# Folding a gate matrix into the second feed-forward matrix, with two dense steps moved, in a fused recurrent-attention and expert kernel

### What does this kernel compute?

```python
# attention: for every t, per head
y_t   = r_t @ state
state = state * w_t - outer(state @ a_t, b_t) + outer(v_t, k_t)
x  = y as (3072, 320)
h  = x @ w_in                       # 320 x 2048
x2 = maximum(0.01 * h, h) @ w_out   # 2048 x 320
logits = x2 @ w_gate                # 320 x 8
e   = argmax(logits); gate_w = softmax(logits)[e]
out = gate_w * (relu(x2 @ w1[e]) @ w2[e])
```

### Which lines change?

`w_out` gets eight more columns, which hold `w_out @ w_gate`. They are made once, at the start: TensorE turns `w_out` in eight pieces, ScalarE copies each piece out, TensorE multiplies it by `w_gate`, and ScalarE and VectorE split the result into high and low parts. Every `down` then multiplies 328 columns in place of 320, and the last eight are the logits. `turn_x2`, `x2T_in` and `gate` are gone. `w_in` and `w_out` now land whole in tiles of their own instead of passing through the staging tiles; `w_out` comes first. `lp` shares the memory of `u0`. Besides, `down 5` and `up 7` move from ahead of the second `products` to between the two halves of `scores`, `down 6` stands behind both halves, and `down 7` behind `outputs`.

```diff
 down:
-                        mm = nc.tensor.matmul(ps[:, OO + s, 0:DM], hT[y][:, i % 2, h, s * P:s * P + P],
+                        mm = nc.tensor.matmul(ps[:, OO + s, 0:DM + E], hT[y][:, i % 2, h, s * P:s * P + P],
...
-        def turn_x2(pe, m):
...
-        def gate(pe, m):
...
+        def fold_turn(pe, g):
+            if g % 2 == 0:
+                pe.wait_ge(out_landed[g // 2], 16)
+            if g:
+                pe.wait_ge(fold_out, g)
+            raw_ = raw_out[:, 2 * g:2 * g + 2, 0:DM]
+            for h in range(2):
+                for j in range(2):
+                    nc.tensor.transpose(ps[:, OO, 2 * P * j + h * P:2 * P * j + h * P + P], raw_[:, h, j * P:j * P + P], ident[:])
+                mm = nc.tensor.matmul(ps[halves[h], OO + 1, 0:P], raw_[:, h, 2 * P:DM], ident[:], start=True, stop=True)
+            mm.then_inc(fold_turned, 1)
+
+        def fold(pe, g):
+            pe.wait_ge(fold_out, g + 1)
...
+            for h in range(2):
+                to = ps[:, HH + h, g * E:g * E + E]
+                for j in range(2):
+                    nc.tensor.matmul(to, fT[g % 2][:, 2 * P * j + h * P:2 * P * j + h * P + P], wgate[:, j, :],
+                                     start=(j == 0), stop=False)
+                mm = nc.tensor.matmul(to, fT[g % 2][halves[h], 4 * P:5 * P], wgate[halves[h], 2, :], start=False, stop=True)
+            mm.then_inc(fold_made, 1)
+
+        def fold_in(act, g):
+            act.wait_ge(fold_turned, g + 1)
+            if g >= 2:
+                act.wait_ge(fold_made, g - 1)
+            nc.scalar.copy(fT[g % 2][:, 0:5 * P], two(OO)[:, 0:5 * P]).then_inc(fold_out, 1)
...
         def gate_in_(act, m):
-            act.wait_ge(lg_made, m + 1)
-            nc.scalar.copy(logits[:, m].rearrange("p s e -> p (s e)"),
-                           ps[:, OO + 1, 2 * P:2 * P + 2 * E]).then_inc(lg_out, 1)
+            act.wait_ge(h_used, NS * (m + 1))
+            nc.scalar.copy(logits[:, m], ps[:, OO:OO + 2, DM:DM + E]).then_inc(lg_out, 1)
...
 TensorE:
             turn_r(0, 0)
             turn_r(0, 1)
+            fold_turn(pe, 0)
+            for g in range(1, NS):
+                fold_turn(pe, g)
+                fold(pe, g - 1)
+            fold(pe, NS - 1)
             join_y1(0)
...
                 state(n)
-                if dense:
-                    down(pe, m, 5)
-                    up(pe, m, 7)
                 if more:
                     products(p, 1)
                 scores(n, 0)
                 if dense:
-                    down(pe, m, 6)
+                    down(pe, m, 5)
+                    up(pe, m, 7)
                 scores(n, 1)
                 if dense:
+                    down(pe, m, 6)
+                outputs(n)
+                if dense:
                     down(pe, m, 7)
-                outputs(n)
                 if more:
                     turn_state(n)
                 if n + 2 < NCH:
                     turn_w(n + 2, 0)
-                if dense:
-                    turn_x2(pe, m)
                 if n + 2 < NCH:
                     turn_w(n + 2, 1)
                 turn_x(pe, n)
-                if dense:
-                    gate(pe, m)
...
 ScalarE:
             wa_in(0)
-            load_part(act, 0)
-            load_part(act, 1)
+            act.wait_ge(ld_b, 64)
             load_gate()
-            two_parts(0)
-            two_parts(2)
+            for i in range(NF // OD):
+                load_out(act, i)
             wa_in(1)
             act.wait_ge(init, NINIT)
             bks_in(0)
+            for i in range(5):
+                load_in(act, i)
             gn_in(0)
             r_in(0)
-            two_parts(4)
-            act.wait_ge(init, NINIT)
+            for g in range(0, 5):
+                fold_in(act, g)
             turned_blocks(act, 0)
+            for g in range(5, NS):
+                fold_in(act, g)
+            act.wait_ge(fold_made, NS)
+            nc.scalar.copy(gate_cols(0), folded).then_inc(fold_high, 1)
+            for c in range(NF // FO):
+                part_high(c)
             join_y2(0)
...
 VectorE:
-                if dense:
-                    leaky(dve, m, 7)
                 if more:
                     l_in(p, 1)
                 scores(n, 0)
                 if dense:
+                    leaky(dve, m, 7)
+                scores(n, 1)
+                if dense:
                     low(dve, m, 7)
-                scores(n, 1)
...
 after the last chunk:
             down(pe, last, NS - 2)
             down(pe, last, NS - 1)
-            turn_x2(pe, last)
-            gate(pe, last)
```

More of the change, by code:

```diff
@@ L91, in fused @@
         lw = sb("lw", [P, SUB, SUB])
-        lp = sb("lp", [P, (SUB - 1) * (SUB - 1)])
+        lp = u0[:].rearrange("p i e -> p (i e)")[:, 0:(SUB - 1) * (SUB - 1)]
         mask = sb("cmask", [P, C])
@@ L100, in fused @@
         pm = bk[:].rearrange("p (y o q) t -> p y o q t", y=2, o=2)
-        win = [fb("win_high", [P, 2, F1], F32R), fb("win_low", [P, 2, F1], F32R)]
-        wrest = [fb("wrest_high", [P, F1 // 2], F32R), fb("wrest_low", [P, F1 // 2], F32R)]
-        wout = [fb("wout_high", [P, NF, DM], F32R), fb("wout_low", [P, NF, DM], F32R)]
+        W_TILES = (("win", [P, 2, F1]), ("wrest", [P, F1 // 2]), ("wout", [P, NF, DM + E]))
+        high_tiles = [fb(name + "_high", shape, F32R) for name, shape in W_TILES]
+        with ExitStack() as landing:
+            raw_in, raw_rest, raw_out = [landing.enter_context(nc.sbuf_tensor(name + "_raw", shape, F32, side="right"))
+                                         for name, shape in W_TILES]
+        win, wrest, wout = [[high_, fb(name + "_low", shape, F32R)] for high_, (name, shape) in zip(high_tiles, W_TILES)]
         wgate = fb("wgate", [P, 3, E])
+        with ExitStack() as folding:
+            fT = [folding.enter_context(nc.sbuf_tensor("fT%d" % x, [P, 6 * P], F32, side="right")) for x in range(2)]
         xT = [fb("xT_high", [P, 3, 2 * P], F32R), fb("xT_low", [P, 3, 2 * P], F32R)]
@@ L109, in fused, with place @@
         x2 = fb("x2", [P, 2, DM])
[L111 to L123, removed]
+        FO, OD = 2, 4
+        parts = [("out", f, FO) for f in range(0, NF, FO)]
+        parts += [("in", j, 1024 * h) for j in range(2) for h in range(2)] + [("rest", 0, 0)]
+        def place(c, x):
             kind, i, n = parts[c]
-            stage = stages[0 if c % 2 == 0 else 1 if kind == "in" else 2]
             if kind == "in":
-                return stage, lambda x: win[x][:, i, n:n + 1024]
+                return (*win, raw_in)[x][:, i, n:n + 1024]
             if kind == "rest":
-                return stage, lambda x: wrest[x][:]
-            return (stage[:, 0:n * DM].rearrange("p (f n) -> p f n", n=DM), lambda x: wout[x][:, i:i + n, :])
+                return (*wrest, raw_rest)[x][:]
+            return (*wout, raw_out)[x][:, i:i + n, 0:DM]
         most = fb("most", [P, 1])
@@ L161, in fused @@
         pads, ti_loaded, t_stored = sem("pads"), sem("ti_loaded"), sem("t_stored")
-        w_part = [sem("w_part_even"), sem("w_part_odd"), sem("w_part_even_late"), sem("w_part_odd_late")]
+        out_landed = [sem("out_landed%d" % i) for i in range(NF // OD)]
+        in_landed = [sem("in_landed%d" % i) for i in range(5)]
         gate_in, w_high, w_low = sem("gate_in"), sem("w_high"), sem("w_low")
@@ L166, in fused @@
         h_made, hT_out, h_used = sem("h_made"), sem("hT_out"), sem("h_used")
-        x2_out, x2_stored, x2_turned, x2T_out, lg_made, lg_out = (sem("x2_out"), sem("x2_stored"), sem("x2_turned"),
-                                                                  sem("x2T_out"), sem("lg_made"), sem("lg_out"))
+        x2_out, x2_stored, lg_out = sem("x2_out"), sem("x2_stored"), sem("lg_out")
+        fold_turned, fold_out, fold_made = sem("fold_turned"), sem("fold_out"), sem("fold_made")
+        fold_high, fold_low = sem("fold_high"), sem("fold_low")
         NINIT, NPAD, NZERO = 22, 4, 5
@@ L212, in up @@
             if m == 0 and i == 0:
-                pe.wait_ge(w_low, 5)
+                pe.wait_ge(w_low, len(parts))
             if i == 0:
@@ L232, in down @@
             if i == 0:
-                pe.wait_ge(w_low, len(parts))
                 if m:
                     pe.wait_ge(lg_out, m)
+                else:
+                    pe.wait_ge(fold_low, 1)
             for s in range(2):
@@ new lines, in fold @@
+        def fold(pe, g):
+            pe.wait_ge(fold_out, g + 1)
+            if g == 0:
+                pe.wait_ge(gate_in, 64)
+            for h in range(2):
[5 more added lines that the diff above has]
+            mm.then_inc(fold_made, 1)
@@ L262, in turned_blocks @@
+        def fold_in(act, g):
[3 more added lines that the diff above has]
+            nc.scalar.copy(fT[g % 2][:, 0:5 * P], two(OO)[:, 0:5 * P]).then_inc(fold_out, 1)
+        folded = ps[:, HH:HH + 2, 0:NS * E].rearrange("p h (g e) -> p g h e", e=E)
```

(65 more changed lines are left out.)

### What does the profiler show before the change?

One profiled execution on the slowest core, in us unless ns is written; L12 is line 12 of the kernel. 1 busy time (PEld: TensorE's weight loads), 2 busy tenths in 40 slices (PEclk: granted clock), 3 DMA queues, 4 the chain that ended last, 5 costly groups with the idle time before them and its releaser, 6 DMA issues. The chain is left out here.

```text
span 1207.8 us, 43924 instructions
## 1 busy us (share of the span) xinstructions
PE 1116.9 (92%) x19715; PEld 888.2 (74%) x19715; DVE 687.6 (57%) x1118; ACT 385.8 (32%) x598; POOL 231.6 (19%) x248
## 2 busy tenths in 40 slices
PE   3488999999999999999999999999679999999996
PEld 3477989998989899898989989888654444444443
DVE  5648667666767576676767586533254444444441
ACT  1314233342424243323324242322203333333331
POOL 7334111111102011111111010100011222222221
PEclk8657999999999999999999999999869999999998
DMA  8344323242404133332324040305690110111100
GB/s 139 76 77 90 47 55 52 45 63 42 65 8 82 23 59 47 57 50 53 54 45 62 13 73 6 58 3 223 154 359 19 32 31 31 34 34 34 34 26 5
DMA packets 106160, 74.20 MB, mean 61 GB/s; under 512 B 76590, under 2 KB 95281, under 8 KB 105970
## 3 DMA queue, kind: packets, MB, share of 16 engines
q0 software_dynamic: 11696, 34.42, 15.4%
q1 hardware_dynamic: 90370, 33.87, 11.7%
q10 hardware_dynamic: 3904, 3.06, 1.0%
HBM read 58.73 MB, written 13.24 MB: 60 GB/s over the span
## 5 line engine op out<-in xcount | busy, mean ns | idle before, releaser
L325 DVE SCALAR_TENSOR_TENSOR hraw<-hraw 128x512 f32<-128x512 f32 x96 | 66.3, 691 | 152.3 <-ACT hraw L293 152.3
L293 ACT COPY hraw<-cps 128x512 f32<-128x512 f32 x96 | 56.2, 585 | 276.8 <-PE cps L226 276.8
L1799 PE MATMUL ey_ps<-w,ehT 128*64 x448 | 126.9, 437 | 2.1 <-DVE ew2b L1885 2.1
L239 PE MATMUL cps<-wout_high,hT_high 128*128 128x320 f32 x384 | 128.5, 335 | 0.1
L1801 PE MATMUL ey_ps<-ew2b,ehT 128*64 128x320 f32 x448 | 126.9, 437 | 0.0
L239 PE MATMUL cps<-wout_low,hT_high 128*128 128x320 f32 x384 | 118.6, 309 | 0.4 <-issue 0.4
L239 PE MATMUL cps<-wout_high,hT_low 128*128 128x320 f32 x384 | 118.6, 309 | 0.0
L222 PE MATMUL cps<-xT_high,win_high 128*128 128x256 f32 x384 | 110.9, 289 | 4.5 <-DVE xT_low L1085 2.6
L1799 PEld LDWEIGHTS ey_ps<-w,ehT 128*64 128x64 f32 x448 | 61.9, 138 | 67.9 <-issue 19.6
L222 PE MATMUL cps<-xT_high,win_low 128*128 128x256 f32 x384 | 108.2, 282 | 0.0
L222 PE MATMUL cps<-xT_low,win_high 128*128 128x256 f32 x384 | 108.0, 281 | 0.0
(11 more groups left out here) (239 smaller groups left out, 2440.2 us busy)
## 6 DMA issues: line engine op xcount, KB each, us to landing
w<-in_moe_w SPq DMA_DIRECT2D x8, 1280.0 KB, 14.2
w<-in_moe_w SPq DMA_DIRECT2D x8, 1024.0 KB, 13.4
wa<-in_w POOLq DMA_DIRECT2D x12, 320.0 KB, 7.9
wa<-in_a POOLq DMA_DIRECT2D x12, 320.0 KB, 8.2
bk<-in_b POOLq DMA_DIRECT2D x24, 160.0 KB, 5.0
bk<-in_k POOLq DMA_DIRECT2D x24, 160.0 KB, 5.2
rv<-in_r POOLq DMA_DIRECT2D x24, 160.0 KB, 4.4
rv<-in_v POOLq DMA_DIRECT2D x24, 160.0 KB, 5.2
```

Source lines behind the costliest of these rows:

```text
L239: mm = nc.tensor.matmul(ps[:, OO + s, 0:DM], hT[y][:, i % 2, h, s * P:s * P + P], wout[x][:, 2 * i + h, :], start=(i == 0 and h == 0 and ( ...
L293: nc.scalar.copy(hraw[:, i % 2], ps[:, HH:HH + 2, 0:2 * P]).then_inc(h_raw, 1)
L325: nc.vector.scalar_tensor_tensor(out=hraw[:, i % 2], in0=h, scalar=SLOPE, in1=h, op0=ALU.mult, op1=ALU.max).then_inc(h_leaky, 1)
L1799: nc.tensor.matmul(y_ps[halves[0], s % 2, 0:DM], hT[:, half, f, 0:HT], wt["w2"][:, bass.ds(e, 1), half * 4 + f, :], start=first, stop=last)
```

### What were the times without the change?

| | before |
|---|---|
| time, median of 3 | 1204.42 us (1201.53 to 1205.26) |
| profiled execution: time / span | 1209.56 / 1207.8 us |
| TensorE (PE) busy | 1116.9 us, 92% of the span |
| VectorE / ScalarE / GpSimd busy | 687.6 / 385.8 / 231.6 us |
| stretch 46 to 70 us: PE busy, granted clock | 12.70 us, 0.64 |
| stretch 70 to 112 us: PE busy, granted clock | 34.20 us, 0.66 |
| stretch 112 to 810 us: PE busy, granted clock | 680.80 us, 1.00 |

### Did it help?

Run time went up by 1.3%.

The changed kernel takes 1222.34 us, median of 4 runs (1220.50 to 1223.56), against 1204.84 us of the kernel before: 1.0131 times as long, 95% interval 1.0099 to 1.0164. It is slower; the medians differ by 17.5 us. The two profiled executions differ by 11.9 us (spans 1219.7 and 1207.8), because that of before lies above its own median.

What follows compares the result with a forecast made beforehand. TensorE's instruction stream was taken to set the pace from 112 to 810 us. Gains of 22 us in the chunks and 4 after them, less 11 at the start, made 15 us: 1189 us, between 1178 and 1202.

Steps and rivals of the forecast that it cites:

- the price of the fold: At the start: eight rounds take about 19 us at full clock, end near 68 us and delay the recurrence by 11 us.
- The turn in a round: In each fold round at the start: six turns take about 0.65 us, beside 1.72 us for the gate product.
- The granted clock of 0.64: At the start: the fold takes more than its 19 us at full clock, since the granted clock there is 0.64.
- The prediction's strongest way to the other side: At the start: low-clock fold of 35 us, weight loads hold up block transfers, 28 us lost, about 1207 us; slower had chance 0.1.
- The gain in the chunks: In eleven chunks of the loop: 2.37 us of turn and gate saved, 0.35 us added, net 2.0 each, 22 us.
- The eight columns: In 96 matmuls of each chunk: eight more columns at about 0.45 ns each cost 0.35 us a chunk.
- The moved steps: In the chunks: VectorE starts its triangular inversion some 2 us earlier; otherwise the split of x ends too late.
- The tail: After the last chunk, ahead of the routing: 4 us saved, 2.4 for TensorE and the rest for copies between.
- The feared side effects: At the start: turned-block loads wait behind five fold copies; in the slow case large weight loads hold up small block transfers.

### Why was the prediction wrong?

**The main cause.** The change makes `w_out @ w_gate` once, at the start, in eight rounds on TensorE. That fold runs from 47.8 to 87.8 us, 40.0 us long, and stands on TensorE ahead of the join, the recurrence's first matmuls, which moves from 57.02 to 87.76 us. With one round in place of eight, and all else as in the changed kernel, the join was back at 56.83 us and the kernel took 0.989 of the time before, where the changed kernel takes 1.0131: the seven rounds cost 2.4%, 29 us, more than all that the change gains. A 512-column matmul added to each round made the fold 16 us longer and the kernel 13 us.

**The step that failed: the price of the fold.** The prediction took 19 us for the eight rounds at full clock, an end near 68 us and a delay of 11 us for the recurrence. The fold took 40.0 us, and the join came 30.7 us later; the first dense step (`up`) came 25.1 us later, because the stretch between the two took 49.5 us in place of 55.2, as it also did with one round (49.9). Two errors, both open to see in the trace before:
- The turn in a round was priced at 0.65 us, by the turn of `x2`, which is six transposes in a run. The fold's turn alternates transposes with ordinary matmuls by the identity for the last 64 columns, as the turn of x at the end of a chunk does, and that took 1.42 us there (435.43 to 436.85 in the rows below). Measured in the fold at full clock: 1.46 us. The product was priced rightly, at 1.72 us. Eight rounds at full clock are then 8 x 3.18 = 25.4 us.
- The granted clock of 0.64 in that stretch was named and then hardly used: from 47 to 68 are 21 us. Five of the eight turns and seven of the eight products ran at half clock, at 2.48 us in place of 1.46 and 2.95 in place of 1.72: 13.7 us more. A wait of 0.8 us for ScalarE's first copy makes up the rest of the 40.0 us. The prediction's strongest way to the other side (35 us of fold, 1207 us in all) was right about the low clock and too short; the weight loads, which it feared would hold up the transfers of the turned blocks, cost nothing (below).

```profile
435.43 0.38 PE L204 MATMUL cps<-ident,yn 128*128 128x128 f32 x2
435.75 0.44 PE L207 MATMUL cps<-ident,yn 128*64 128x128 f32 x4
436.12 0.44 PE L204 MATMUL cps<-ident,yn 128*128 128x128 f32 x2
436.48 0.44 PE L207 MATMUL cps<-ident,yn 128*64 128x128 f32 x4
436.85 1.78 PE L258 MATMUL cps<-wgate,uT 128*128 128x8 f32 x12
```

**The gain in the chunks: right in kind, and in this execution too large by a third.** Predicted: 2.0 us a chunk, 22 in eleven. Measured from first `up` to the last chunk's join: 15.3 us in ten chunks, 1.5 each. Over the five profiled executions with the same steps in these chunks they took 639.0 to 646.2 us from join to join, against 658.8 before: a gain of 13 to 20 us, with the forecast of 20 at its edge. The eight columns cost about what was forecast: 150 ns from start to start in place of 147, so 0.3 us a chunk where 0.35 was taken. TensorE's busy time in those chunks fell by 17.7 us (650.1 to 632.4), and its idle time grew by 2.5 (14.8 to 17.3), mostly in gaps for which the profile names no cause. In the last chunk there was hardly a gain to see; its length follows the clock (60.3 us at 0.92, 57.4 at 0.97, 55.6 at 1.00, with the same order of steps, and 56.1 at 1.00 before).

**The moved steps: right.** The claim was that they let VectorE start its triangular inversion some 2 us earlier, and that without them the split of x would come too late. The inversion began 45.2 us after a chunk's join, where it was 47.7 before and 47.6 with the old order (medians of ten chunks). With the old order put back, `up` waited 12.6 us for that split, against 1.1 us, and ten chunks took 653.8 us instead of 643.6. Against the kernel with the old order in the last chunk alone, on the same chip, that cost 9.3 us. Before the change those chunks took 658.8 us, so in these executions the moves make the larger part of the gain, and the removed work with the old order only 5.0 us.

**The tail: wrong mechanism.** 4 us were forecast for turn, copies and gate ahead of the routing; it was 0.8. The block ahead of the routing ends with a wait for the store of the last `x2` rows (9.6 us from its issue to the routing before, 8.7 after), and the logits had been ready 5 us earlier even before the change.

**The feared side effects: no cost.** The loads of the turned blocks did wait behind five copies on ScalarE, until 65.69 us, and had landed by 70.56, well ahead of the join at 87.76. With one round in place of eight, and the same loads and splits, the first `up` came 5.5 us earlier than before the change.

**Sum.** Forecast: 11 - 22 - 4 = -15 us. In the profiled executions: 25.1 - 15.3 + 4.8 (clock of the last chunk) - 0.8 - 1.8 (experts) = +12 us; the medians differ by 17.5, because the profiled execution was 4.7 us above the median before and 0.9 below it after. The clock of the last chunk and the experts' 1.8 us are not the change's: from the routing to the end, with the same code, the experiments took 332.6 us once and 334.4 in the others.

### What carries over to other kernels?

Work that is done once, to save a little in every step, is free only where its engine waits anyway: here 7.5 us of idle time were to be had ahead of the join, and 40 us were put there. Price such work by a row of the same form and in the same stretch, at the clock that the stretch is granted, not by a row that looks alike in another stage. Before counting a gain at the end of a stage, look which of its last instructions the next stage waits for; here it was a store.

### What did the runs show of the hardware?

TensorE kept half clock while it was busy without a pause: 34.00 of 34.00 us at a granted clock of 0.51 in the fold (54 to 88 us), and 55.12 of 55.90 us at 0.53 with a 512-column matmul added to each round. The fold of the changed kernel had begun at the full level of 2.4 GHz (a granted clock of 1.00 from 47.8 to 54.0 us), and the level fell to 1.2 GHz between 54.3 and 54.7 us, in the middle of matmuls that had run back to back since 50.03. Six fp32r matmuls a round, of the form that runs at full clock in the chunks, did not change that: 43.80 of 43.80 us busy at 0.50 (52.4 to 96.2 us). The Trainium skill, in "TensorE: Matmul & The Clock Gate", Part 1, says that "the default state is throttled, and activity releases the throttle". If activity is read as busy time, the traces here do not agree for this stretch, and no run tells why.

A turn made of transposes and identity matmuls in alternation took 1.42 to 1.46 us, where six transposes in a run took 0.65 us.
